# Fused attention and experts: exponentials in PSUM, both first tiles ahead, and another division of the early work

**Profiler page.** How to read it: one execution, slowest core, us unless ns; L and a number is a source line. 1 busy time by engine, 2 the same in 40 slices (tenths; PEclk the granted TensorE clock), 3 DMA queues, 4 the chain that set the end, 5 groups by cost and what they waited for, 6 DMA issues and landing times.

```text
span 1635.1 us, 24950 instructions
## 1 busy us (share of the span) xinstructions
PE 1613.8 (99%) x8423; PEld 1434.3 (88%) x8423; DVE 1059.8 (65%) x1717; ACT 675.5 (41%) x1371; POOL 707.4 (43%) x475
## 2 busy tenths in 40 slices
PE   6999999999999999999999999999999999999999
PEld 4887778998898899899899899889889988989988
DVE  7777577566566566876656656678655668565663
ACT  4655423344344344344334334434434434433432
POOL 3334204345345444543544534545444454453451
PEclk8999999999999999999999999999999999999999
DMA  5443301221221211212122122122121213212211
GB/s 164 148 120 120 110 1 53 78 78 51 77 76 52 77 65 64 78 52 78 52 77 77 51 77 77 51 77 77 53 70 60 77 52 110 84 52 78 77 52 39
DMA packets 70927, 121.13 MB, mean 74 GB/s; under 512 B 5824, under 2 KB 18112, under 8 KB 70848
## 3 DMA queue, kind: packets, MB, share of 16 engines
q1 hardware_dynamic: 69760, 118.02, 21.8%
q10 hardware_dynamic: 1088, 2.10, 0.4%
HBM read 116.96 MB, written 3.15 MB: 73 GB/s over the span
## 4 chain that ended last, share of the span: by engine, by line
PE 92%; DVE 6%; issue 1%; ACT 0%; DMA 0%; SPq 0%; DVEq 0%; ACTq 0%
PE h_ps L903 11%; PE h_ps L905 11%; PE h_ps L904 11%; PE y_ps L904 10%; PE y_ps L905 10%; PE y_ps L903 10%; PE x_ps L905 4%; PE x_ps L903 4%; PE x_ps L904 4%; PE pt_ps L905 2%; PE pt_ps L904 2%; PE s_ps L905 2%; PE pt_ps L903 2%; PE s_ps L903 2%; PE s_ps L904 2%; PE x_ps L639 1%
## 5 line engine op out<-in xcount | busy, mean ns | idle before, releaser
L1313 POOL TENSOR_TENSOR w_lo<-stage,w_hi 128x1024 fp32r<-128x1024 f32 x88 | 223.5, 2564 | 386.2 <-ACT w_hi L1308 386.2
L1294 POOL TENSOR_TENSOR w_ops<-stage,w_ops 128x512 fp32r<-128x512 f32 x176 | 231.6, 1327 | 339.2 <-ACT w_ops L1289 339.2
L1666 DVE SCALAR_TENSOR_TENSOR hh_lo<-work,hh_hi 128x384 fp32r<-128x384 f32 x264 | 266.5, 1014 | 95.3 <-ACT hh_hi L1588 54.7
L905 PE MATMUL y_ps<-w_hi,hh_lo 128*128 128x512 f32 x704 | 274.9, 390 | 0.0
L904 PE MATMUL y_ps<-w_lo,hh_hi 128*128 128x512 f32 x704 | 274.7, 390 | 0.0
L903 PE MATMUL y_ps<-w_hi,hh_hi 128*128 128x512 f32 x704 | 274.6, 390 | 0.0
L1560 ACT ACTIVATE work<-h_ps 128x384 f32<-128x384 f32 x88 | 43.3, 492 | 460.0 <-PE h_ps L905 460.0
L903 PE MATMUL h_ps<-x_sums,w_ops 128*128 128x384 f32 x528 | 176.9, 335 | 1.2 <-ACT work L1566 1.2
L905 PE MATMUL h_ps<-x_sums,w_ops 128*128 128x384 f32 x528 | 176.7, 335 | 0.0
L904 PE MATMUL h_ps<-x_sums,w_ops 128*128 128x384 f32 x528 | 176.6, 334 | 0.0
L905 PEld LDWEIGHTS y_ps<-w_hi,hh_lo 128*128 128x128 f32 x704 | 132.1, 188 | 27.7
(11 more groups left out here) (222 smaller groups left out, 3619.5 us busy)
## 6 DMA issues: line engine op xcount, KB each, us to landing
stage<-moe_w SPq DMA_DIRECT2D x88, 1024.0 KB, 5.0
v_sb<-v_windows SPq DMA_DIRECT2D x24, 256.0 KB, 3.3
k_raw<-k_twice SPq DMA_DIRECT2D x24, 256.0 KB, 2.9
k_sb<-k_windows SPq DMA_DIRECT2D x12, 256.0 KB, 2.8
q_raw<-q_twice SPq DMA_DIRECT2D x24, 128.0 KB, 3.2
result<-acc SPq DMA_DIRECT2D x12, 256.0 KB, 2.0
stage<-moe_w SPq DMA_DIRECT2D x4, 512.0 KB, 5.4
stage<-moe_w ACTq DMA_DIRECT2D x4, 512.0 KB, 4.2
```

The source lines that it names most:

```text
L905: return pe.matmul(dst, w_lo, m_hi, start=False, stop=last, skip_group_check=adds_on)
L1294: pool.tensor_tensor(w1_op(i, 1), RAW_OPS[i], w1_op(i, 0).bitcast(F32), ALU.subtract).then_inc(ops_done, 1)
L1313: pool.tensor_tensor(lo, raw, hi.bitcast(F32), ALU.subtract).then_inc(w2_done, 1)
L1666: dve.scalar_tensor_tensor(quarter(hh_lo, g, f, side), source, 0.0, quarter(hh_hi, g, f, side).bitcast(F32), ALU.max, ALU.subtract).then_i ...
```

**Timings so far.**

| | us |
|---|---|
| median of 3 runs (1637.99 to 1638.8) | 1638.03 |
| the profiled execution, its own time | 1636.95 |
| its span in the trace | 1635.1 |
| busy: PE | 1613.8 |
| busy: DVE | 1059.8 |
| busy: POOL | 707.4 |
| busy: ACT | 675.5 |

**Computes.**

```python
scores = scale * np.matmul(q, k.transpose(0, 1, 3, 2)) + bias      # bias: slope of the head times distance
scores = np.where(is_global | is_local, scores, -1e9)
a = np.exp(scores - scores.max(-1, keepdims=True))
a = a / (a.sum(-1, keepdims=True) + 1e-9)
x = np.matmul(a, v)                          # to (1536 tokens, 512)
P = gate(x @ w_gate)                         # exp, then 8 rounds of dividing by row and column sums
x = sum(P[:, e:e+1] * (np.maximum(x @ w1[e], 0) @ w2[e]) for e in range(8))
p = domain_probs / (domain_probs.sum(-1, keepdims=True) + 1e-9)
out = sum(p[:, e:e+1] * (np.maximum(x @ w1b[e], 0) @ w2b[e]) for e in range(4))
```

**Change tried.** The order of the tiles becomes (0,0), (1,0), (0,1), ... , so that the two narrow first tiles are tiles 0 and 1, and tile 6 is split like its neighbours. ACT writes the exponentials over the scores in PSUM (before: in place in SBUF), and DVE scales them from PSUM into SBUF. EPS is a second column beside each sum, and a reduction adds the two. In the lead the scores take four PSUM banks. The masks and tables of the wide tiles are built in steps 2 to 5. W1 is loaded through ACT's queue, W2 through SP's, and POOL alone splits both, from the moment the last table is built; W1 is cut into pieces of 256 columns in place of 128 rows. Behind the lead the values are weighed for two units in every other step. First tiles load only the part of keys and values that they use.

```diff
@@ -55,11 +55,12 @@
     WARM_UPS = 8
 
 
-    POOL_PIECES, SPLIT_UNITS, LOAD_UNITS = 2, (4, 6), (5, 7, 8, 9)
+    COLS = 2 * P
     LEAD_UNITS = FIRST_BLOCKS[0][1] // P * PAIRS
 
 
-    SPLIT_TILES = [t for t in range(5, BATCH * TILES) if t % TILES]
+    ORDER = [(b, 0) for b in range(BATCH)] + [(b, t) for b in range(BATCH) for t in range(1, TILES)]
+    SPLIT_TILES = list(range(5, BATCH * TILES))
     SIDE, HALF_F = TOKENS // 4, FF // 2
     SIDE_TILES, SUPER_TILES = SIDE // P, 2 * SIDE // P
     FG = FC // 4
...
         THREE = LEAD_UNITS + 4
 
+        WIDE_UNITS = LEAD_UNITS + 4
+
+        def bank_of(u):
+
+            return u % 4 if u < WIDE_UNITS else u % 2
+
+        def bank(u):
+            return [*s_ps, *y_ps][bank_of(u)]
+
+        def bank_free(pe, u):
+
+            before = [v for v in range(u) if bank_of(v) == bank_of(u)]
+            if before:
+                pe.wait_ge(norm_done, 2 * (before[-1] + 1))
+
         def probs_of(u):
             return u % 3 if u < THREE else u % 2
 
@@ -239,8 +256,11 @@
             return acc[m // NT][:, m % NT, :]
 
 
-        def width(t):
-            return FIRST if t == 0 else WINDOW
+        def is_first_tile(tile):
+            return ORDER[tile][1] == 0
+
+        def width(tile):
+            return FIRST if is_first_tile(tile) else WINDOW
 
         def load_limits(sp):
 
...
@@ -299,24 +319,25 @@
             pe.wait_ge(q_done, i + 1)
             pe.wait_ge(k_done, i + 1)
 
-            pe.wait_ge(biased, 2 * (u - 1))
+            bank_free(pe, u)
             for par in range(2):
                 for k in (k_hi, k_lo):
-                    mm = pe.matmul(s_ps[u % 2][:, par * WINDOW:(par + 1) * WINDOW], q_parts[i % 2][:, par, :],
+                    mm = pe.matmul(bank(u)[:, par * WINDOW:(par + 1) * WINDOW], q_parts[i % 2][:, par, :],
                                    k[i % 2][:, par, :], start=(k is k_hi), stop=(k is k_lo))
             mm.then_inc(score_done, 1)
 
         def window_of(s):
 
             tile = s * HALF // PAIRS
-            return tile // TILES, tile % TILES, s * HALF % PAIRS, s % 2
+            return (*ORDER[tile], s * HALF % PAIRS, s % 2)
 
         def load_queries_and_keys(sp, s):
             b, t, first, buf = window_of(s)
             if s >= 2:
...
@@ -330,12 +351,24 @@
             if s >= 2:
 
                 sp.wait_ge(pv_done, HALF * (s - 1))
-            sp.dma_start(v_sb[buf][:, :, :],
-                         v_windows[b, t, :, :, first * P:(first + HALF) * P]).then_inc(v_in[buf], 16)
+            cols = slice(first * P, (first + HALF) * P)
+            if t == 0:
+                sp.dma_start(v_sb[buf][0:GLOBALS, 0, :], v_windows[b, t, 0:GLOBALS, 0, cols]).then_inc(v_in[buf], 16)
+                sp.dma_start(v_sb[buf][:, 1, :], v_windows[b, t, :, 1, cols]).then_inc(v_in[buf], 16)
+            else:
+                sp.dma_start(v_sb[buf][:, :, :], v_windows[b, t, :, :, cols]).then_inc(v_in[buf], 16)
+
+        def values_loaded(s):
+
+            return 16 * sum(2 if window_of(x)[1] == 0 else 1 for x in range(s % 2, s + 1, 2))
 
         def load_gates(sp):
             sp.dma_start(wg[:, :, :], w_gate.rearrange("(c p) e -> p c e", p=P)).then_inc(gate_in, 16)
-            sp.dma_start(mix[:, :, :], probs.rearrange("(t p) e -> p t e", p=P)).then_inc(mix_in, 16)
+            shares = probs.rearrange("(b t p) e -> p b t e", b=BATCH, p=P)
+            sp.dma_start(mix[:, 0:BATCH, :], shares[:, :, 0, :]).then_inc(mix_in, 16)
+            for b in range(BATCH):
+                rest = BATCH + b * (TILES - 1)
+                sp.dma_start(mix[:, rest:rest + TILES - 1, :], shares[:, b, 1:TILES, :]).then_inc(mix_in, 16)
 
         def load_windows_and_first_expert(sp):
             for s in range(2, ALL_UNITS // HALF):
@@ -344,12 +377,12 @@
                         load_split(sp, u)
                 else:
                     load_queries_and_keys(sp, s)
-                if s == 2:
-                    load_w1(sp, w1a, 0, 0)
-                else:
+                if s > 2:
                     load_values(sp, s - 1)
                 if s == 4:
                     load_gates(sp)
+                if s == 7:
+                    load_w2(sp)
             load_values(sp, ALL_UNITS // HALF - 1)
 
             sp.wait_ge(score_done, ALL_UNITS)
@@ -455,10 +488,13 @@
 
         def other_masks(dve, u):
 
-            if u == 0:
+            if u == 2:
                 find_kept(dve, slice(SEG_A, SEG_A0))
-            if u == 1:
+            if u == 3:
                 find_distances(dve, slice(SEG_A, SEG_A0))
+            if u in (4, 5):
+                for hp in range((u - 4) * HALF, (u - 3) * HALF):
+                    build_tables(dve, hp, slice(SEG_A, SEG_A0))
...
 
-            t, hp = u // PAIRS % TILES, u % PAIRS
-            W = width(t)
+            tile, hp = u // PAIRS, u % PAIRS
+            W = width(tile)
             if u < PAIRS:
                 build_tables(dve, hp, slice(SEG_A0, TABLE))
 
                 dve.wait_ge(table_done, 2 * hp + 2)
-            elif u < 2 * PAIRS:
-                build_tables(dve, hp, slice(SEG_A, SEG_A0))
+            elif tile == BATCH:
 
                 dve.wait_ge(table_done, 2 * PAIRS + 2 * hp + 2)
...
                 dve.wait_ge(turn_done, before[-1] + 1)
             for par in range(2):
-                s = s_ps[u % 2][:, par * WINDOW:par * WINDOW + W]
+                s = bank(u)[:, par * WINDOW:par * WINDOW + W]
                 p = p_sb[probs_of(u)][:, par, 0:W]
                 row = table[:, 2 * hp + par, :]
-                if t == 0:
+                if is_first_tile(tile):
                     bias = row[:, SEG_A0:TABLE]
                 else:
                     s, p = (x.rearrange("p (c k) -> p c k", c=2) for x in (s, p))
@@ -521,17 +556,19 @@
 
         def normalise(dve, u):
 
-            W = width(u // PAIRS % TILES)
+            W = width(u // PAIRS)
 
             dve.wait_ge(exp_done, 2 * u + 2)
-            sm = sums[:, u % 2, :]
-            dve.tensor_scalar(sm, sm, EPS, None, ALU.add).then_inc(norm_step, 1)
+            sm = shares_of[:, u % 2, :]
+            if u < 2:
+                dve.wait_ge(eps_done, 1)
+            dve.tensor_reduce(sm, sums[:, u % 2, :, :], AX_X, ALU.add).then_inc(norm_step, 1)
             dve.wait_ge(norm_step, 2 * u + 1)
             dve.reciprocal(sm, sm).then_inc(norm_step, 1)
             dve.wait_ge(norm_step, 2 * u + 2)
             for par in range(2):
-                pr = p_sb[probs_of(u)][:, par, 0:W]
-                dve.tensor_scalar(pr, pr, sums[:, u % 2, par:par + 1], None, ALU.mult).then_inc(norm_done, 1)
+                dve.tensor_scalar(p_sb[probs_of(u)][:, par, 0:W], bank(u)[:, par * WINDOW:par * WINDOW + W],
+                                  sm[:, par:par + 1], None, ALU.mult).then_inc(norm_done, 1)
 
         def x_low(dve, tile):
 
...
         def exponentials(act, u):
-            W = width(u // PAIRS % TILES)
+            W = width(u // PAIRS)
+            act.wait_ge(biased, 2 * u + 2)
             for par in range(2):
-
-                act.wait_ge(biased, 2 * u + par + 1)
                 p = p_sb[probs_of(u)][:, par, 0:W]
-                act.activation(p, p, ACT.Exp, bias=neg_max[:, u % 2, par:par + 1],
-                               scale=-1.0, accum_out=sums[:, u % 2, par:par + 1]).then_inc(exp_done, 1)
+                act.activation(bank(u)[:, par * WINDOW:par * WINDOW + W], p, ACT.Exp, bias=neg_max[:, u % 2, par:par + 1],
+                               scale=-1.0, accum_out=sums[:, u % 2, par, 0:1]).then_inc(exp_done, 1)
 
         def copy_turned(act, u):
...
                 pe.wait_ge(qk_in[buf], 3 * 16 * loads)
-            if u >= 2:
-
-                pe.wait_ge(biased, 2 * (u - 1))
+            bank_free(pe, u)
             for par in range(2):
-                mm = pe.matmul(s_ps[u % 2][:, par * WINDOW:par * WINDOW + W], q_sb[buf][:, 2 * i + par, :],
+                mm = pe.matmul(bank(u)[:, par * WINDOW:par * WINDOW + W], q_sb[buf][:, 2 * i + par, :],
                                k_sb[buf][:, i, 0:W], start=True, stop=True)
             mm.then_inc(score_done, 1)
 
...
@@ -641,6 +675,24 @@
                                    start=(c == 0), stop=(c == 1))
             mm.then_inc(pv_done, 1)
 
+        def weigh_two(pe, u):
+
+            s = u // HALF
+            pe.wait_ge(v_in[s % 2], values_loaded(s))
+            if u % PAIRS == 0:
+
+                pe.wait_ge(x_done, u // PAIRS)
+            pe.wait_ge(turn_copied, u + 2)
+            for v in (u, u + 1):
+                for c in range(2):
+                    n = GLOBALS if is_first_tile(u // PAIRS) and c == 0 else P
+                    for par in range(2):
+                        h = 2 * (v % HALF) + par
+                        mm = pe.matmul(x_ps[par * HD:(par + 1) * HD, v % PAIRS, :],
+                                       v_sb[s % 2][0:n, c, h * HD:(h + 1) * HD], pt_sb[v % 2][0:n, c, par, :],
```

(132 more changed lines are left out.)

38 lines of the change are left out of this document (18 added, 20 removed).

**Forecast.** The prediction took the lead to be bound by attention steps mostly waiting for DVE, and the rest by PE's own work and gaps: 1638.0 - 7 (lead) - 3 (pairs) - 1 (split tile, DVE delays) = 1627 us, range 1621 to 1633 us.

**Outcome.** The edit hardly moved the run time (-0.17%).

The changed kernel takes 1633.86 us (median of 20 runs, 1633.0 to 1638.75), the kernel before 1637.41 us (20 runs, 1636.45 to 1638.8): a ratio of 0.9983, 95% interval 0.9978 to 0.9989. That is 3.55 us less, and 0.9 us above the top of the predicted range. The profiled execution took 1633.22 us, with a span of 1631.4 us. The 20 times lie in two groups, 12 from 1633.0 to 1634.1 us and 8 from 1635.4 to 1638.75 us, and the profiled execution is one of the first.

What follows compares the result with a forecast made beforehand.

Steps and rivals of the forecast that it cites:

- The gain of the lead: Up to the first h matmul: narrow second tile and DVE freed of POOL bring h from 45.27 to 38 us, 7 us gained.
- ten of 2.2 us and 5 us of masks and tables: Lead: ten narrow steps from about 9.5 us, masks and tables, and 1.5 us for x tiles bring h to 38 us.
- The narrow second tile: Lead: the second tile has 144 keys in place of 256, counted within the 7 us gain.
- 0.52 from 20 to 30 us: Lead of the kernel before: PE idles, mostly with steps waiting for DVE, enough for its granted clock to stand there.
- Weighing for two units at a time: First expert: halves the 39 stops before x_ps, 11.9 us together; PE hides part, so 3 us of 6 counted.
- My strongest way to the other side: First block and expert: POOL's late pieces cost 10 us, pairs wait for ACT's copy 19 times 0.6 us; 1645 us; slower: 0.05.
- The longer way of the exponentials: Exponentials' path through DVE and ACT: costs them little, and they have room; no time booked.
- One more split tile and DVE's missing delays: A split tile in place of a narrow plain one, and DVE no longer delayed: 1 us gained together.
- only PE's own work and gaps count behind the lead: Behind the first h matmul: PE is busy nearly throughout, so nothing else was counted there.

**Why the prediction was wrong.**

**The outcome in short.** The change wins 6.4 us in the lead (the first h matmul starts at 38.84 us in place of 45.27 us), mainly because PE's transposes no longer wait for a DVE that POOL holds up: 0.8 us of such waits in place of 10.7 us. It loses 3.2 us of it in the first expert (146.2 us from the first h matmul to the last y matmul of the sixth token tile, 143.0 us before), because a score bank is now released only after DVE's scaling and the scores wait for it: 8.4 us of such waits, none before. The forecast had 4 us of gain there. With the exponentials and the bank's release as before and the values in pairs, the part behind the first block's h took 114.8 us, against 116.5 us in the changed kernel and 114.2 us before. The lead did not win more because PE ran most of it at half clock, with steps of 3.36 us where 1.9 us was measured at the full one: the same lead ended at 42.27 us when the full clock came back 9 us later.

**The gain of the lead (forecast 7 us, measured 6.4 us): right in half of its mechanism, and in its size by luck.** DVE freed of POOL was right. In the kernel before, two mask operations took 2.44 and 2.45 us beside POOL's subtraction, and take 0.28 and 0.35 us now. Keeping POOL back is not enough: POOL waiting for the tables, put alone into the kernel before (with W2 through SP's queue), left the first h at 45.20 us and the time at 1637.7 us, since two scalings out of SBUF then took 3.35 and 4.54 us beside POOL. With POOL waiting but the exponentials in SBUF, h started at 41.4 us at a clock that came back as early as in the changed kernel, 2.6 us later than with them in PSUM. The Trainium skill states this in SBUF — State Buffer, Who interferes with whom: a DVE instruction with two SBUF inputs, or in a two-port mode, and a GpSimd one that reads SBUF can hold each other up, in the two-port modes for the whole instruction, and one with at most one SBUF input outside those modes does not. The traces agree: 2.45 us against 0.35 us for the two-input masks, 2.55 or 3.35 us against 0.88 us for the scaling out of SBUF and out of PSUM beside POOL, and 0.15 us for the reduction beside POOL. What the four score banks in the lead and the smaller loads add was not tried by itself.

The steps were the wrong half. I counted ten of 2.2 us and 5 us of masks and tables besides. The narrow steps took 3.36 us at half clock; the masks and tables cost PE nothing, since it stayed busy for 10.00 of 10 us while DVE made them. The two errors nearly cancel at 38 us, and where the clock came back at 40.5 us the same lead ended at 42.27 us. In a run whose clock stood at 1.00 the steps took 1.9 us, so 2.2 us is a price for the full clock. The narrow second tile brought nothing that shows: with the old order of tiles h started at 38.56 us, in a trace whose clock came back 4.6 us sooner.

**What I missed: PE's clock in the lead.** I read 0.52 from 20 to 30 us in the profile before as a witness of PE's idling for DVE, and took for granted that fewer waits would raise it. They did not: in the changed kernel PE is busy for 10.00 of 10 us from 20 to 30 us and the granted clock is 0.50. At that level PE itself is the lead's limit. The first h then depends on when the full clock (2.4 GHz) comes back (all with the exponentials in PSUM and the bias first, one trace of each):

| kernel | clock back at, us | first h at, us |
|---|---|---|
| changed kernel | 31.5 | 38.84 |
| values one unit at a time (same lead) | 40.5 | 42.27 |
| more warm-up ahead, W1 later | 40.1 | 42.13 |
| old order of tiles | 26.9 | 38.56 |
| useless matmuls in steps 2 to 5 | 13.6 | 36.28 |
| old order, one unit at a time | 17.7 | 35.23 |

The first two rows have the same lead, so the moment varies by itself. With the new order and no added matmuls the times spread widely (1633.0 to 1638.75 us in 20 runs; 1630.24 to 1637.28 us in 11 with values one unit at a time). With wider scores or added matmuls in steps 2 to 5 they lie close together and lower (1629.49 to 1631.99 and 1629.66 to 1632.09 us, 5 runs each). That the moment of the clock makes the spread fits this, but each kernel has one trace, so it is argued and not shown. The new order cost about 4 us (1633.86 against 1629.85 us) where I had booked it as part of the gain. The Trainium skill says in TensorE: Matmul & The Clock Gate, What's actually happening, that the throttled state is the default and that activity releases it. That agrees in so far as added work went with the faster times. Against it stands PE's 0.50 while it was busy by the profile for 10.00 of 10 us, and no run here settles why; in the traced run of the kernel with added matmuls the clock was back before the first of them.

**Weighing for two units at a time (forecast: 3 us gained; measured: nothing gained, 0.3 to 1 us lost).** The stops before x_ps did shrink, from 11.9 to 8.8 us. I had taken the rest of the step as given. But every other step lost the weighing that had given DVE its time, in the same change that holds a score bank until the scaling is done instead of until the bias is. The chain from transposes over bias and scaling to the next scores is 2.2 us, the h matmuls are 1.4 us, and PE waits: from the last h matmul to the scores it took 11.1 us in 12 such steps, where 0.12 us each is the least. With pairs undone the stretch behind the first h took 145.25 us in place of 146.2 us, in the old order 143.93 in place of 144.74 us. Three traces of the same first expert (the changed kernel, more warm-up, useless matmuls: 146.2, 145.9 and 145.5 us) differ by as much, and in the old order the times with and without pairs are the same (1629.85 and 1629.96 us). So the loss is hardly clear of the scatter, but a gain of 3 us is excluded. My strongest way to the other side, at 5%, named a wait of pairs, but for ACT's copy, and 10 us of waits for POOL's late pieces. Neither came: up to 270 us the longest wait of PE for ACT is 0.2 us, and none is for POOL. (Its own terms, 10 and 19 times 0.6 us on top of 1627, add to 1648 and not to its 1645.)

**The longer way of the exponentials (forecast: nothing; measured: 0.9 us lost in the first block and 1.1 us behind it).** I asked only whether DVE and ACT had room, and not what the score bank would wait for. This term, put at nothing, is the one that failed in substance. Up to the first y matmul every traced kernel with the exponentials in PSUM and the bias first took 29.7 us, with pairs or without, in either order; the kernel before took 28.8 us, and without pairs and in the old order the 0.9 us is five stops of PE before scores that DVE's scaling ends. Behind it, with the new order and one unit at a time, the exponentials in PSUM took 115.5 us and those in SBUF, with the bank released at the bias, 114.4 us; with two units at a time it was 116.5 and 114.8 us. The two edits belong together, so the place and the release were not parted, but the waits name the release. In the first block SBUF costs 1.2 us more (31.0 against 29.7 us), for its scalings stand beside POOL.

**One more split tile and DVE's missing delays (forecast: 1 us gained; measured: 0.8 to 1.5 us lost).** The scores of the first expert did get 1.0 us cheaper (17.9 against 18.9 us, from first to last start in each step), but 18.0 us with the old order: the split tile is not what did it. The narrow units had stood in the second block, where h has only 256 tokens and DVE's steps are the limit. Wide ones took their place: PE stood still for 3.15 of 25 us there, 0.10 before. With the old order the stretch behind the first h was 1.5 us shorter (144.74 against 146.2 us), without pairs 1.3 us (143.93 against 145.25 us). This loss and the last are one: with the new order kept but the bank released at the bias and no pairs, the part behind the first y matmul took 114.4 us, 0.2 us more than before. In these traces wide units in the second block cost time only while a bank is held until the scaling.

**The sum.** Forecast: 1638.0 - 7 - 3 - 1 = 1627. Measured in the same terms: 1637.4 - 6.4 + 1.0 (pairs, 146.2 - 145.25) + 1.3 (order, 145.25 - 143.93) + 0.9 (the first block, 29.7 - 28.8) = 1634.2, against 1633.9 us. The step that failed is the one from "only PE's own work and gaps count behind the lead" to counting gaps that go, without asking whether DVE's chain still fits into what PE has left to do: 4 us of gain were forecast there, 3.2 us of loss were measured.

**What to carry to other kernels.**

Before work is taken out of PE's short steps, or a buffer is held longer, add up the chain on the other engines that has to fit beside what is left: 2.2 us of DVE did not fit beside 1.4 us of matmuls. A change that only moves where a result is written can move the moment at which a buffer comes free. When a stretch shows a half clock, cost its PE work at that level, and ask whether it will be the limit once the other waits are gone; here the lead with 256 keys in its second tile ended no later than the one with 144. When one engine holds up another, look at all the operations of the other: moving POOL's start only moved the collision, from the masks (2.45 us each) to the scalings (3.35 and 4.54 us).

**What the runs showed of the hardware that I had not expected.**

- Added work went with a faster kernel: eight matmuls of 128 columns into an unused bank, 1633.9 to 1629.9 us (20 and 5 runs, not measured side by side). Nine added ahead of step 2 did not keep the clock in the traced run (it fell at 12.8 us, h at 42.13 us).
- PE busy for 10.00 of 10 us and yet at 0.50: 46 matmuls from 20 to 30 us in the changed kernel, 59 with added matmuls and the clock at 1.00.
- One and the same lead ended at 38.84 us and at 42.27 us, as the clock came back at 31.5 or at 40.5 us.
- The profile prints a granted clock of 1.00 where it has no record yet: in the run with values one unit at a time it prints 1.00 before 40.5 us, while four scores matmuls take 2.08 us, their duration at the lower level.
- At full clock the lead meets the next limit: PE waited 3.5 us (and 2.6 us with the added matmuls) for queries behind W1's 2 MB. In the changed kernel's half-clock steps, from 14 to 30 us, PE does not wait for them.
- Scaling one unit before biasing the next, the same operations in another order, cost 17 us: DVE and ACT then took turns (ACT's waits for the bias rose from 21.5 to 76.6 us), and the clock was at 0.50 for 10.2 us of the first expert.
